# Sliding-window attention, SoLU layer and routed experts on one core: the pick of the first expert spread over four iterations, tile 0 divided by ScalarE, and a reordered hand-over to the experts

**Profiler page.** How to read it: one execution, slowest core, us unless ns; L and a number is a source line. 1 busy time by engine, 2 the same in 40 slices (tenths; PEclk the granted TensorE clock), 3 DMA queues, 4 the chain that set the end, 5 groups by cost and what they waited for, 6 DMA issues and landing times.

```text
span 856.8 us, 16713 instructions
## 1 busy us (share of the span) xinstructions
PE 814.5 (95%) x5089; PEld 688.6 (80%) x5090; DVE 491.4 (57%) x1592; ACT 439.3 (51%) x1031; POOL 431.4 (50%) x588
## 2 busy tenths in 40 slices
PE   7879999999999999998999898999999999999995
PEld 4668888888888888887888776888788888888884
DVE  5698787888778888688886751143623141421120
ACT  5665566665566665555655534264736353523221
POOL 6766885777858777586863604040534030310000
PEclk9989999999999999999999998999999999999998
DMA  9522233322233222322114656172856271111110
GB/s 335 194 88 63 76 98 100 112 76 76 76 109 101 100 76 75 94 91 72 53 38 162 233 194 236 37 228 63 282 172 189 72 241 37 26 49 37 43 37 22
DMA packets 38256, 95.64 MB, mean 112 GB/s; under 512 B 4909, under 2 KB 6957, under 8 KB 38192
## 3 DMA queue, kind: packets, MB, share of 16 engines
q1 hardware_dynamic: 30000, 74.88, 26.3%
q0 software_dynamic: 4160, 12.61, 3.9%
q10 hardware_dynamic: 4032, 7.37, 2.9%
HBM read 80.14 MB, written 15.76 MB: 112 GB/s over the span
## 4 chain that ended last, share of the span: by engine, by line
PE 79%; DVE 6%; ACT 4%; issue 4%; POOL 2%; SPq 2%; DMA 2%; ACTq 1%; DVEq 0%; POOLq 0%
PE XB L1597 15%; PE HB L1568 15%; PE HB L1748 14%; PE bank L1771 11%; PE bank L1777 5%; PE bank L1506 3%; PE bank L1757 3%; PE bank L1530 2%; PE bank L1528 2%; PE bank L1494 2%; PE bank L1495 2%; PE HB L1614 2%; DVE LTl L1119 1%; ACT WH L824 1%; PE bank L1730 1%
## 5 line engine op out<-in xcount | busy, mean ns | idle before, releaser
L637 POOL DMA_INDIRECT out<-yr,ids x28 | 28.3, 1009 | 214.7 <-issue 209.7
L719 ACT ACTIVATE prob<-prob,nmax 128x260 f32<-128x260 f32 (+1 forms) x192 | 93.3, 489 | 71.4 <-DVE nmax L1040 71.4
L1377 DVE TENSOR_TENSOR hTl<-bank,hTh 128x512 fp32r<-128x512 f32 x54 | 36.7, 688 | 138.3 <-ACT hTh L941 136.1
L527 POOL TENSOR_SCALAR prob<-prob,rinv 128x132 f32<-128x132 f32 (+1 forms) x192 | 73.7, 395 | 33.5 <-DVE rinv L1057 23.2
L523 POOL TENSOR_TENSOR prob<-prob 128x256 f32<-128x256 f32 x80 | 59.6, 745 | 61.0 <-ACT prob L719 60.6
L627 POOL TENSOR_TENSOR WL<-est,WH 128x1024 fp32r<-128x1024 f32 x24 | 58.4, 2456 | 62.5 <-ACT WH L824 62.4
L1212 DVE TENSOR_TENSOR WL<-est,WH 128x1024 fp32r<-128x1024 f32 x40 | 50.1, 1286 | 46.0 <-ACT WH L824 45.8
L947 ACT ACTIVATE yr<-bank,gates 128x512 f32 (+1 forms) x28 | 19.3, 688 | 106.6 <-PE bank L1777 101.0
L1040 DVE CUSTOM_DVE_ANT_0 prob<-bank,mask 128x260 f32<-128x260 f32 (+1 forms) x192 | 70.1, 401 | 5.7 <-POOL iota8i L501 3.3
L935 ACT ACTIVATE hbuf<-HB 128x512 f32<-128x512 f32 x54 | 32.1, 596 | 78.9 <-PE HB L1748 78.8
L824 ACT CAST WH<-est 128x1024 fp32r<-128x1024 f32 x64 | 63.3, 1045 | 15.2 <-issue 11.8
(11 more groups left out here) (206 smaller groups left out, 2049.3 us busy)
## 6 DMA issues: line engine op xcount, KB each, us to landing
est<-w SPq DMA_DIRECT2D x64, 512.0 KB, 4.9
kraw<-kT SPq DMA_DIRECT2D x24, 528.0 KB, 3.6
qraw<-qT SPq DMA_DIRECT2D x24, 512.0 KB, 4.6
xs<-routed ACTq DMA_DIRECT2D x28, 257.0 KB, 2.8
vt<-v SPq DMA_DIRECT2D x24, 256.0 KB, 2.6
routed<-padrow SPq DMA_DIRECT2D x8, 257.0 KB, 3.0
wst<-w_in SPq DMA_DIRECT2D x4, 512.0 KB, 7.3
parked<-w_outT SPq DMA_DIRECT2D x4, 512.0 KB, 9.3
```

Source lines behind the costliest of these rows:

```text
L527: pool.tensor_scalar(prob[:, h, divided(a)], prob[:, h, divided(a)], rinv[:, h:h + 1], 1.0, ALU.mult, ALU.mult).then_inc(normed, 1)
L719: act.activation(prob[:, h, scored(a)], prob[:, h, scored(a)], ACT.Exp, bias=nmax[:, h:h + 1], scale=-1.0, accum_out=esum[:, h, 0:1]).then ...
```

**Starting point.**

| what | value |
|---|---|
| time, median of three | 858.41 us |
| profiled execution, its own time | 858.53 us |
| its span | 856.8 us |
| TensorE busy | 814.5 us (95%) |
| mean granted TensorE clock | 0.986 |
| VectorE, ScalarE, GpSimd busy | 491.4, 439.3, 431.4 us |
| TensorE idle on GpSimd's prob, tiles 0 to 2 | 6.5 us in 4 waits |
| TensorE idle on ScalarE's hbuf | 3.9 us in 2 waits, longest 3.7 |
| VectorE's low half of the queries at 68.39 us | 3.44 us, beside GpSimd's KL of 2.42 us from 68.32 us |
| VectorE's pick of the first expert | 383.38 to 388.37 us, one instruction of it 2.23 us |
| ScalarE's four copies of the second expert's weights | 515.29 to 519.16 us |

**Computes.**

```python
def _attn_ref(q, k, v, n_sink, window):            # B, H, S, D = 4, 8, 768, 64; n_sink 4, window 128
    scores = (1.0 / np.sqrt(D)) * np.matmul(q, k.transpose(0, 1, 3, 2))
    keep = is_sink | in_window                       # pos < n_sink, or 0 <= row - pos < window
    scores = np.where(keep, scores, -1000000000.0)
    scores = scores - np.max(scores, axis=-1, keepdims=True)
    a = np.exp(scores)
    a = a / (np.sum(a, axis=-1, keepdims=True) + 1e-09)
    return np.matmul(a, v)
...
def _moe_ref(x, w_in, w_out, g_ln):                  # x 3072 x 512, w_in 512 x 1024, w_out 1024 x 512
    h = x @ w_in
    e = np.exp(h - np.max(h, axis=-1, keepdims=True))
    solu = h * (e / (np.sum(e, axis=-1, keepdims=True) + 1e-09))
    mu = np.mean(solu, axis=-1, keepdims=True)
    var = np.mean((solu - mu) ** 2, axis=-1, keepdims=True)
    return ((solu - mu) / np.sqrt(var + 1e-06) * g_ln) @ w_out
...
def _moe2_ref(x, w_gate, w1, w2):                    # E = 8 experts, w1 E x 512 x 1024, w2 E x 1024 x 512
    logits = x @ w_gate
    expert_idx = np.argmax(logits, axis=1)
    probs = np.exp(logits - logits.max(-1, keepdims=True))
    probs /= probs.sum(-1, keepdims=True) + 1e-09
    gate_w = probs[np.arange(N), expert_idx]
    for e in range(E):
        mask = expert_idx == e
        h = np.maximum(x[mask] @ w1[e], 0.0)
        out[mask] = gate_w[mask, None] * (h @ w2[e])
    return out
```

**Modification.**

- Tile 0: ScalarE divides heads 4 to 7 (new function divide_first), GpSimd heads 0 to 3. GpSimd instead copies the fourth block of the first weight, and TensorE gets two idle matmuls more there.
- Iteration 1: GpSimd waits for the low half of the queries before it splits the keys of a later tile; the low parts of the second weight are made two heads later, and in the second product the low parts of this weight come last.
- The pick of the first expert, one block of 16 dependent small instructions after iteration 18, is cut into four steps that run inside iterations 19 to 22.
- Last iteration: ScalarE moves x2 ahead of the first weight copy, and VectorE does one weight block instead of two ahead of the positions; two expert products stand in front of the rank and the count that the routing needs.
- Experts: ScalarE's four copies of the second expert's weights, and the low parts behind them, move into the loop, into the first tile that it runs (tile 2). GpSimd sends tile 1 before its low parts.

```diff
--- before.py
+++ after.py
@@ -193,6 +193,7 @@
         inverse = sem("inverse")
         inv_step = sem("inv_step")
         normed = sem("normed")
+        normed_act = sem("normed_act")
         merged = sem("merged")
         below_made = sem("below_made")
         transposed = sem("transposed")
@@ -295,6 +296,10 @@
 
             return p + 1 if a == 0 else HP + min(p, 1) + 1 if a == 1 else HP + 1 + a
 
+        def divisions(a):
+
+            return H * a - (H // 2 if a > 0 else 0)
+
         def paired(a):
 
             return a - -(-a // NQ)
@@ -413,6 +418,7 @@
             first = sp.value_load(order[0:1, E:E + 1], min_val=0, max_val=(E - 1) * REGION)
             sp.dma_start(xs[:, :], routed[bass.ds(first, P), :]).then_inc(xs_in, 16)
 
+            firsts = [sp.value_load(order[0:1, e:e + 1], min_val=0, max_val=E - 1) for e in range(READY)]
             sp.wait_ge(attended, sunk(NT))
             def load_expert(e, which):
                 for c in range(CH):
@@ -432,7 +438,7 @@
                     sp.dma_start(dst, src).then_inc(est_in[c], 16)
 
             for e in range(READY):
-                load_expert(e, sp.value_load(order[0:1, e:e + 1], min_val=0, max_val=E - 1))
+                load_expert(e, firsts[e])
 
             sp.wait_ge(pads_at, 1)
             for n in range(E):
@@ -538,7 +544,11 @@
                     return
                 if sunk(a) > 0:
                     pool.wait_ge(sink_T, sunk(a))
-                pool.wait_ge(normed, H * a + H)
+                if a == 0:
+                    pool.wait_ge(normed, H // 2)
+                    pool.wait_ge(normed_act, H // 2)
+                else:
+                    pool.wait_ge(normed, divisions(a) + H)
                 for r in range(2):
                     high = sinkp[:, SK * r:SK * r + SK].bitcast(F32R).rearrange("p (h s) -> p h s", h=H)
                     pool.tensor_copy(high, prob[:, :, P:P + NS]).then_inc(sink_copied, 1)
@@ -587,6 +597,8 @@
                 if row:
                     send_row(t - 2, par)
                 if ahead is not None:
+                    if t == 1:
+                        pool.wait_ge(q_low, split(t + 2))
                     split_low(t + 3, 1 - par, ahead)
 
             pool.sem_inc(y_free, YR - 1)
@@ -598,8 +610,7 @@
             normalise(0, 0)
             normalise(0, 1)
             in_high(1)
-            normalise(0, 2)
-            normalise(0, 3)
+            in_high(3)
             copy_sinks(0)
             make_mask(1)
             split_low(1, 1, 1, slice(0, 2))
@@ -655,19 +666,20 @@
 
                     pool.wait_ge(y_sent, 16 * s)
                     pool.sem_inc(y_free, 1)
-                    pool.wait_ge(y_row, s + 2)
                     pool.wait_ge(xs_meta, s + 1)
                     stand(pool)
                     for k in range(YR):
                         with pool.If(s % YR == k):
+                            pool.wait_ge(y_row, s + 2)
+                            stand(pool)
                             send_slot(s, k)
                 pool.reg_mov(base, pool.snap(pool.snap(base) + tiles))
 
 
             pool.wait_ge(x2_done, NT)
             send_ready(0)
+            send_ready(1)
             expert_low(1, 1, range(LOWV, CH))
-            send_ready(1)
             pool.wait_ge(counts_done, 1)
             with pool.register("tiles_before") as base:
                 pool.reg_mov(base, 0)
@@ -718,6 +730,13 @@
                     act.wait_ge(masked, H * a + h + 1)
                     act.activation(prob[:, h, scored(a)], prob[:, h, scored(a)], ACT.Exp, bias=nmax[:, h:h + 1], scale=-1.0,
                                    accum_out=esum[:, h, 0:1]).then_inc(exped, 1)
+
+            def divide_first(p):
+
+                act.wait_ge(inverse, p + 1)
+                for h in (2 * p, 2 * p + 1):
+                    act.activation(prob[:, h, divided(0)], prob[:, h, divided(0)], ACT.Copy,
+                                   scale=rinv[:, h:h + 1]).then_inc(normed_act, 1)
 
             def move_pt(a, p):
                 act.wait_ge(transposed, 2 * a + p + 1)
@@ -874,9 +893,10 @@
             split_first_query(3)
             in_high(2)
             exps(0, 2)
+            exps(0, 3)
             move_pt(0, 0)
-            exps(0, 3)
-            in_high(3)
+            divide_first(2)
+            divide_first(3)
             if not sinkless(0):
                 sink_high(0)
             move_pt(0, 1)
@@ -951,13 +971,12 @@
             end = NT - 1
             move_row(end - 2, 1)
             gate(end - 2)
-            expert_high(0, 0, range(0, 1))
             move_x2(0)
-            expert_high(0, 0, range(1, DC))
-            solu_exp(end)
             act.wait_ge(xs_meta, 1)
             load_slot(1)
-            expert_high(0, 0, range(DC, CH - 2))
+            expert_high(0, 0, range(0, DC - 1))
+            solu_exp(end)
+            expert_high(0, 0, range(DC - 1, CH - 2))
             move_row(end - 1, 0)
             gate(end - 1)
             expert_high(0, 0, range(CH - 2, CH))
@@ -988,7 +1007,6 @@
             act.wait_ge(pads_sent, 16 * (E - 1))
             load_slot(3)
             move_y(1, yr[:, 1, :], gates[:, 1:2])
-            expert_high(1, 1, range(DC, CH))
             total = act.value_load(route[0:1, E:E + 1], min_val=E, max_val=SLOTS)
 
             def expert(e, par, base, first, split):
@@ -1009,6 +1027,9 @@
                     act.wait_ge(xs_meta, s + 2)
                     with act.If(s < total - 1):
                         load_slot(s + 2)
+                    if isinstance(e, int) and e == 0:
+                        with act.If(n == first):
+                            expert_high(1, 1, range(DC, CH))
                     if split:
 
                         with act.If(n == 0):
@@ -1052,8 +1073,10 @@
                 dve.wait_ge(inv_step, HP * a + p + 1)
                 cols = slice(2 * p, 2 * p + 2)
 
-                if a > 0:
-                    dve.wait_ge(normed, H * (a - 1) + 2 * p + 2)
+                if a == 1 and p >= HP // 2:
+                    dve.wait_ge(normed_act, 2 * p + 2 - H // 2)
+                elif a > 0:
+                    dve.wait_ge(normed, divisions(a - 1) + 2 * p + 2)
                 dve.reciprocal(rinv[:, cols], rden[:, cols]).then_inc(inverse, 1)
 
             def keep_prev(a, p):
@@ -1183,10 +1206,10 @@
 
             def in_low(c):
 
-                if c < DC // 2:
-                    dve.wait_ge(w_first, c + 1)
+                if c == DC - 2:
+                    dve.wait_ge(w_high, 1)
                 else:
-                    dve.wait_ge(w_high, c + 1 - DC // 2)
+                    dve.wait_ge(w_first, min(c, DC - 2) + 1)
                 dve.tensor_tensor(WIL[:, c, :], wst[c][:, :], WIH[:, c, :], ALU.subtract).then_inc(w_low, 1)
 
             def out_low(k):
@@ -1225,6 +1248,8 @@
                     invert(t + 1, 0)
                 if row and moe:
                     choose(t - 2)
+                if t in range(TALLY + 3, TALLY + 7):
+                    pick(t - TALLY - 3)
                 if att:
                     mask_scores(t + 1, 1, at)
                 if moe:
@@ -1233,18 +1258,18 @@
                     wprime_low()
                 if att:
                     invert(t + 1, 1)
-                if t == 1:
-                    out_low(2)
                 if att:
                     mask_scores(t + 1, 2, at)
                 if t == 1:
-                    out_low(3)
+                    out_low(2)
                 if moe:
                     half_max(t, 1)
                     solu_max(t)
                 if att:
                     invert(t + 1, 2)
                     mask_scores(t + 1, 3, at)
+                if t == 1:
+                    out_low(3)
                 if row:
                     position(t - 2, par)
                 if att and at == 0:
@@ -1266,8 +1291,6 @@
                     lT_lower(t, 0)
                 if att:
                     x_low(t + 1)
-                if t == TALLY + 2:
-                    pick()
 
             SL = SLOTS + 2
             num, start, acc, term = (rowt_f[:, n * SL:n * SL + SL] for n in range(4))
@@ -1284,26 +1307,29 @@
                 op.then_inc(route_step, 1)
                 dve.wait_ge(route_step, n_route[0])
 
-            def pick():
-
-
-                dve.wait_ge(tallied, 1)
-                star_chain(dve.tensor_copy(star[0], XB[0:1, 0, 512 - 2 * E:512 - E]))
-                star_chain(dve.max(star[1], star[0]))
-                star_chain(dve.max_index(star_i[:, :], star[1], star[0]))
-                star_chain(dve.tensor_copy(star[2][:, 0:1], star_i[:, 0:1]))
-                star_chain(dve.tensor_scalar(star[3], iota8[0:1, :], star[2][:, 0:1], None, ALU.add))
-                star_chain(dve.tensor_scalar(star[4], star[3], float(E), -float(E), ALU.is_ge, ALU.mult))
-                star_chain(dve.tensor_tensor(star[3], star[3], star[4], ALU.add))
```

(68 more changed lines are left out.)

**Estimate beforehand.** TensorE, busy 814.5 of 856.8 us, was taken to bound the kernel; gains of 3 + 1.5 + 3.5 + 1.3 + 5 = 14.3 us, less about 1 us for pick steps, gave 845.0 us, 8 times in 10 between 840.0 and 851.5.

**After the run.** Change in run time: -0.61%.

The kernel after takes 852.43 us (median of six runs, 849.59 to 854.51), against 857.62 us (median of six) for the kernel before: the ratio is 0.9939, 95% interval 0.9919 to 0.9959. The profiled execution took 852.42 us, with a span of 850.7 us. So the change gains 5.2 us; the forecast of 845.0 us asked for 12.6.

A forecast was written before the change was run, and what follows sets the result against it.

The forecast's parts named there:

- the start: Tile 0 and iteration 1: transposes end some 3 us sooner with ScalarE dividing; query and key splits taken apart return about 1.5 us.
- the hand-over to the experts: Second expert's weight copies: they hold the relu back, 3.70 us idle and about 3.2 us low clock; gain about 5 us.
- The pick: First expert's pick on VectorE: 2.93 us idle plus about 1.7 us low clock; spread, gain 3.5 us, less about 1 us.
- The last iteration: Last iteration: TensorE's wait of 1.8 us for the positions goes, about 1.3 us of it kept.
- The later count: Before the experts: the count that starts the eight padding writes comes about 1.2 us later, so the padding ends last.
- The wait behind the padding: At the experts: about 1.2 us of TensorE idle time stays behind the padding, too short to cost the clock.

**Why the prediction missed.**

**The main cause of the measured gain is the start.** The kernel after takes 852.43 us (ratio to before 0.9939, interval 0.9919 to 0.9959). With only the edits that act in tiles 0 to 2 the kernel took 852.96 us (0.9951, 0.9934 to 0.9969). The prediction gave 3 us to dividing half of tile 0 on ScalarE and 1.5 us to the split of queries and keys in iteration 1. Both steps were right: the first product of tile 0 starts at 20.00 instead of 22.80 us, the four divisions on ScalarE take 1.28 us, the wait of 1.72 us is gone, and the first rank matmul (it numbers the tokens of a tile within their expert) comes 5.16 us earlier. The lead is 3.3 us just ahead of the wait that went, and 5.3 us behind it. In the traces of the other kernels with the same start the first product starts at 20.5 to 21.0 us and the first rank matmul leads by 3.9 to 5.3 us. The two edits were not run apart.

**The step that failed is the hand-over to the experts.** The prediction said that moving four weight copies behind the relu of tile 2 frees 3.7 us of idle time and about 3.2 us of low clock, that the end of the padding then sets the time, and that 5 us are kept. It stopped one link too early. The padding (eight writes to DRAM, one for each expert) does hold the relu a little: it ends at 506.7 us, ScalarE then issues a load, scales a result tile, enters its loop and begins the relu at 509.38 us. Behind the padding also stands ScalarE's load of tile 3's rows, which TensorE transposes between the two halves of that relu, and the prediction put nothing down for it. In the kernel before, the load was issued at 514.27 us and took 6.2 us, and its rows were transposed at 520.62 us, 0.9 us after the relu had let TensorE go; that was hidden since TensorE was waiting for the relu. The row that showed it was VectorE's copy out of the same rows, at 520.72 us and waiting for the DMA. With the copies gone from the front TensorE waits 0.79 us for the relu and then 5.06 us for the rows, whose load takes 8.24 us, and the clock falls to 0.50 all the same. From the transposes of tile 1's rows to those of tile 3's the kernel after loses 2.76 us of its lead.

**Why the load is slow was shown.** SyncE issues four loads of the third expert's weights from 504.94 us on, ahead of the row load at 507.45 us. When it loads these weights only after tile 3's rows have landed, these rows are in use 2.8 us after their issue, TensorE waits 0.36 us there, the clock stays at 1.00, and the kernel takes 845.09 us (0.9851, 0.9827 to 0.9875): the time that was forecast, but not by the change that was made. With the copies put back ahead, that kernel takes 849.22 us, so moving them is worth 4.1 us (5 were forecast) once the rows are early. With the copies put back in the kernel after, it takes 850.05 us, no more than with the copies moved (852.43): the move of the copies gained nothing in this change. The four weight loads in front are 2.1 MB, which the measured 388 GB/s moves in 5.4 us (an estimate from these two numbers), as much as the row load is longer than 2.8 us.

The Trainium skill, page "DMA: Bandwidth & Descriptors", section "Issuing engines are not separate DMA queues", says that DMAs started by different engines run on the same 16 DMA engines and interleave. The runs agree: a load issued by ScalarE took 8.24 us beside SyncE's loads and 2.8 us without them.

**The pick was over-valued.** The pick of the first expert, one block of 5.0 us on VectorE, was said to cost 2.93 us of idle time and 1.7 us of low clock; cut into four steps it was to gain 3.5 us, less 1 us for steps that hold up scores. The price of the block was right: its iteration took 22.9 us between rank matmuls, where the next three take 18.4. The price of the steps was wrong. Each step runs on VectorE ahead of the next pair of scores, for which ScalarE and TensorE are waiting, so almost its whole length shows: the first took 0.85 us and lies in the iteration that held the block, which is 3.85 us shorter; the second and third took 1.07 and 0.95 us and made theirs 1.16 and 1.02 us longer; the fourth, of 0.7 us, shows as 0.32 us in its own iteration and 0.37 in the next. Net it is 1.0 us. The instruction of 2.23 us in the block, which was feared to show up elsewhere, took 0.21 us in its step. With the pick alone the kernel took 856.03 us (0.998, 0.9968 to 0.9991).

**The last iteration was right**: the wait of 1.8 us for the positions is gone; 1.3 us forecast, 1.76 us measured.

**The later count cost more than was said.** The count is the matmul that starts the padding. The forecast had it 1.2 us later and saw only the padding behind it. It also delays VectorE's x2l of tile 1 (the low part of its input), which stands behind the counting chain and for which TensorE now waits 1.26 us. With rank and count back in their old places the loss of 2.76 us up to tile 3's rows was gone in the trace (lead 6.51 and 6.48 us), but most of that is the load beside the weights, which took 6.22 us there instead of 8.24. What the order itself is shown to cost is under 1 us: from tile 1's to tile 2's rows the kernel after loses 0.85 us of lead, and with the old order nothing, and the load is then issued 0.7 us earlier. The whole time, 849.94 us (two runs; 0.9904, 0.9872 to 0.9936), is not clear of that of the kernel after.

**The wait behind the padding was about right, but it was not the last one.** It was forecast at about 1.2 us, too short to cost the clock. TensorE waited 0.79 us for the relu, and the clock was at 1.00 from 509 to 512 us; the wait of 5.06 us for the rows came next, and by 514 us the clock was at 0.50. Waits of 0.8 to 1.3 us elsewhere in the kernel after did leave the clock at 1.00.

**One gain was not in the forecast.** GpSimd's wait for the finished row now stands inside the branch that chooses the buffer. The last send starts 0.87 us after ScalarE's last result, where it was 1.65 us, and nothing follows it but the landing: 0.8 us at the end of the kernel. It shows in every trace with this edit and in none without it, but no run has it alone.

What stays open is whether moving the copies costs something by itself: 850.05 us with them in front and 852.43 us behind have intervals that overlap, and the row load took 7.08 and 8.24 us in the two traces.

**What to carry to other kernels.**

Before a wait is booked as gain, look for what else arrives within a few microseconds of its end, in every engine that consumes the same data: a wait of another engine on a DMA that ends at the same time (here 0.9 us later) is the next limit. Follow the chain to the landing of the last transfer, not to its issue, and ask which bulk loads start at the same event. Small dependent steps spread over a tight loop are not hidden because the engine is idle a fifth of the time (VectorE was busy for 81% of these iterations before the change); they cost by where they stand.

**What was not expected of the hardware.**

A row load of 257 KB takes 2.8 us in this kernel without weight loads beside it, and 8.24 us beside four weight loads of 512 KB issued 2.5 to 0.7 us earlier from another engine; that is nearly as long as if it had come behind them. It is not the same each time: beside the weight loads it took 6.2 us in the kernel before, 7.08 us with the copies put back, and 6.22 us with rank and count in their old places. What sets the time between 6.2 and 8.24 us was not tested.
